# First attention units: extra matrix products in pauses, value products one step forward, and an earlier load of the first values

**Profile.** How to read it: one execution, slowest core, us unless ns; L and a number is a source line. 1 busy time by engine, 2 the same in 40 slices (tenths; PEclk the granted TensorE clock), 3 DMA queues, 4 the chain that set the end, 5 groups by cost and what they waited for, 6 DMA issues and landing times.

```text
span 934.8 us, 24784 instructions
## 1 busy us (share of the span) xinstructions
PE 883.0 (94%) x9803; PEld 760.0 (81%) x9803; DVE 536.1 (57%) x1008; ACT 341.7 (37%) x750; POOL 329.7 (35%) x347
## 2 busy tenths in 40 slices
PE   6878998999988799999999999999999999999998
PEld 3456777777777588888888888889999999999997
DVE  7988999999996754444444664444324242323331
ACT  6975787787775234210002321252010101111000
POOL 0226645652332799530004763676210202010100
PEclk9987999999999899999999999999999999999999
DMA  4777577567656887430004562562110102000001
GB/s 148 263 265 235 176 245 236 184 216 239 195 167 213 287 270 212 141 113 24 23 23 122 151 179 61 157 189 102 57 46 12 57 1 68 1 34 1 34 1 34
DMA packets 62939, 121.13 MB, mean 130 GB/s; under 512 B 11960, under 2 KB 22216, under 8 KB 60824
## 3 DMA queue, kind: packets, MB, share of 16 engines
q1 hardware_dynamic: 38664, 74.04, 23.8%
q10 hardware_dynamic: 18784, 30.56, 11.2%
q0 software_dynamic: 5424, 15.58, 5.2%
HBM read 93.25 MB, written 26.90 MB: 129 GB/s over the span
## 4 chain that ended last, share of the span: by engine, by line
PE 73%; issue 7%; DVE 7%; ACT 5%; DMA 3%; POOL 3%; DVEq 1%; ACTq 0%; SPq 0%; POOLq 0%
PE moe_banks L1583 24%; PE moe_banks L1504 14%; PE moe_banks L1538 13%; PE moe_banks L1600 8%; PE o_ps L685 4%; DVE pT L797 4%; PE s_ps L649 3%; PE moe_banks L1522 2%; POOL slots L1312 2%; DVE probs L785 2%; DMA bias_table<-staged 2%; ACT staged L185 2%; PE moe_banks L1486 1%; ACT hid L177 1%; DMA x_behind<-x_rows_by_tile,source 1%
## 5 line engine op out<-in xcount | busy, mean ns | idle before, releaser
L1312 POOL TENSOR_TENSOR slots<-x_tok,slots 128x512 fp32r<-128x512 f32 (+1 forms) x116 | 140.9, 1251 | 152.5 <-ACT slots L1403 152.4
L1583 PE MATMUL moe_banks<-yT,slots 128*128 128x384 f32 x1080 | 193.2, 334 | 0.0
L1583 PEld LDWEIGHTS moe_banks<-yT,slots 128*128 128x128 f32 x1080 | 187.9, 188 | 0.5
L1403 ACT CAST slots<-x_tok 128x512 fp32r<-128x512 f32 (+1 forms) x116 | 67.7, 602 | 242.1 <-PE moe_banks L1504 125.4
L1504 PE MATMUL moe_banks<-slots,xT 128*128 x600 | 145.7, 399 | 0.6 <-issue 0.6
L1538 PE MATMUL moe_banks<-slots,hT 128*128 x600 | 140.4, 390 | 0.9 <-POOL slots L1312 0.5
L1538 PEld LDWEIGHTS moe_banks<-slots,hT 128*128 128x128 f32 x600 | 112.5, 188 | 24.7 <-issue 1.5
L1504 PEld LDWEIGHTS moe_banks<-slots,xT 128*128 128x128 f32 x600 | 112.4, 191 | 24.2 <-issue 1.1
L839 ACT ACTIVATE probs<-probs,negmax 128x576 f32<-128x576 f32 x144 | 111.1, 772 | 53.2 <-DVE negmax L785 51.9
L785 DVE CUSTOM_DVE_ANT_0 probs<-s_ps,bias 128x576 f32<-128x576 f32 x144 | 103.4, 751 | 19.4 <-PE s_ps L649 14.4
L685 PE MATMUL o_ps<-pT,v_raw 32*64 32x160 f32 (+1 forms) x4608 | 97.5, 296 | 8.9 <-ACT x_tok L883 5.8
(11 more groups left out here) (186 smaller groups left out, 1016.6 us busy)
## 6 DMA issues: line engine op xcount, KB each, us to landing
x_tok<-in_moe_w ACTq DMA_DIRECT2D x96, 256.0 KB, 3.2
v_raw<-in_v SPq DMA_DIRECT2D x16, 1152.0 KB, 6.6
bias_table<-staged SPq DMA_DIRECT2D x36, 296.0 KB, 3.0
bias<-bias_table SPq DMA_DIRECT2D x32, 288.0 KB, 4.5
result_rows<-y SPq DMA_DIRECT2D x25, 256.0 KB, 2.0
q_raw<-in_q SPq DMA_DIRECT2D x16, 320.0 KB, 3.7
k_raw<-in_k SPq DMA_DIRECT2D x16, 288.0 KB, 3.5
x_tok<-in_moe_w ACTq DMA_DIRECT2D x24, 192.0 KB, 2.4
```

The costliest lines, as they stand in the source:

```text
L1312: nc.gpsimd.tensor_tensor(rest, raw(n, rows), near.bitcast(F32), ALU.subtract).then_inc(part_done(e, part)[0], 1)
L1403: nc.scalar.copy(near, raw(n, rows)).then_inc(near_done, 1)
L1583: last = nc.tensor.matmul(u_ps[m], final_weight(far, slots, m, d, a, f), yT[:, c, d, :], start=(d == 0 and k == 0), stop=(d == KD - 1 and ...
```

**Starting point.**

| what | value |
|---|---|
| time before, median of 3 runs (lowest to highest) | 937.43 us (936.78 to 937.46) |
| time of the profiled execution | 936.62 us |
| span of the profiled execution | 934.8 us |
| TensorE (matmul) busy | 883.0 us, 94% |
| VectorE busy | 536.1 us, 57% |
| ScalarE busy | 341.7 us, 37% |
| GpSimd busy | 329.7 us, 35% |
| mean granted TensorE clock | 0.987 |
| chain that ended last, TensorE's share | 73% |

**Computes.**

```python
def _attn_ref(q, k, v, w1, b1, w2):          # 4 batches, 8 heads, 576 positions, 64 wide
    scores = (1.0 / np.sqrt(D)) * np.matmul(q, k.transpose(0, 1, 3, 2))
    x = (psi_rel / psi_i)[..., None]          # log distance over log position
    h = np.maximum(x @ w1 + b1, 0.0)          # hidden width 32
    bias = h @ w2                             # one value per head and pair of positions
    scores = scores + bias.transpose(2, 0, 1)[None, :, :, :]
    attn = np.exp(scores - np.max(scores, axis=-1, keepdims=True))
    attn = attn / (np.sum(attn, axis=-1, keepdims=True) + 1e-09)
    return np.matmul(attn, v)
...
x = attn_out.transpose(0, 2, 1, 3).reshape(B * S, H * D)
x = _moe_ref(x=x, **moe)
return _moe2_ref(x=x, **moe2)                 # max of three products, then w_out
```

**Patch.** Between the score steps of unit (0, 0), and after the first scores of unit (0, 1), TensorE gets 3 or 5 matrix products of 128x128 on 128x512 whose result nobody reads. They go to a PSUM bank that the value products overwrite later. The value products of unit (0, 0) stand one score step earlier within unit (0, 1). The 1152 KB load of the first values is issued after step 16 of the bias stage, in the same queue as the stores of the bias table, and no longer behind the last bias tile. The loop body for heads 1 to 7 is the same in its order.

```diff
@@ sync engine, after a step of the bias stage
                 if s == 8:
                     sp.dma_start(gate_w[:], w_gate).then_inc(gate_w_in, 16)
+                if s == 16:
+                    load_values(sp, 0, 0)
@@ sync engine, after the bias stage
             for u in range(2):
-                load_values(sp, 0, u)
+                if u:
+                    load_values(sp, 0, u)
                 keys_queries(sp, 1, u)
@@ TensorE
-            def head(it, first):
+            def first_head():
+
+                for s in range(COMB):
+                    scores(0, 0, s + 1)
+                    if s == 0:
+                        pe.wait_ge(bias_sems["evacuated"], BIAS_STEPS - 1)
+                    unread(0, 3 if s < COMB - 1 else 5)
+                scores(0, 1, 0)
+                unread(0, 5)
+                pe.wait_ge(bias_sems["evacuated"], BIAS_STEPS)
+                pe.wait_ge(zeroed, 1)
+                for s in range(COMB):
+                    scores(0, 1, s + 1)
+                    if s + 1 < COMB:
+                        values(0, 0, VALUES[s + 1])
+
+            def unread(u, times):
+
+                for _ in range(times):
+                    nc.tensor.matmul(o_ps[:, QUADRANTS - 1, :], qT[u][0][:, 0:P], kT[u][0][:, 0:BANK], start=True, stop=True)
+
+            def head(it):
                 for u in range(2):
                     previous = (it, 0) if u else (it - 1, 1)
-                    if not (first and u == 0):
-                        scores(it, u, 0)
-                    if first and u == 1:
-                        pe.wait_ge(bias_sems["evacuated"], BIAS_STEPS)
-                        pe.wait_ge(zeroed, 1)
-                    if not first:
-                        values(it - 1, u, VALUES[COMB])
+                    scores(it, u, 0)
+                    values(it - 1, u, VALUES[COMB])
                     for s in range(COMB):
                         scores(it, u, s + 1)
-                        if s == 0 and not first:
+                        if s == 0:
                             outputs(it - 1, u)
-                        if s in VALUES and not (first and u == 0):
+                        else:
                             values(*previous, VALUES[s])
@@
-            head(0, True)
+            first_head()
             pe.wait_ge(turn_gate_in, 16)
             pe.wait_ge(gate_placed, 1)
             with pe.Fori(1, HEADS) as it:
-                head(it, False)
+                head(it)
```

**After the run.** The edit cost 0.54% of the run time.

The changed kernel takes 942.25 us (median of 7 runs, 940.34 to 946.31), the kernel before 937.47 us on the same chip. The ratio is 1.0054 with a 95% interval of 1.0039 to 1.0069: slower by about 5 us, where 2.1 us faster was forecast.

What follows compares the result with a forecast made beforehand. VectorE's work of about 3.0 us a step was to set the pace, with loop entry held by GpSimd's copy. The sum was 937.4 - 2.4 + 0.3 = 935.3 us, range 933.4 to 937.4.

Steps and rivals of the forecast that it cites:

- The clock part of the prediction: First units, about 64.7 to 80 us: unread products keep the clock at 1.00, saving at most 0.75 us per score step.
- the loop body and what follows repeat unchanged, so the lead should last to the end: From the loop start near 83.3 us to the kernel's end: the gain of about 2.4 us was to persist.
- +0.3 us: Bias stage, step 16: cost taken for the early 1152 KB value load, as DMA engines have gaps there.
- -2.4 us: Start of the loop: gain left of about 4 us, because TensorE enters only after the GpSimd copy ending at 83.0.
- the load's way to a slower end: Bias stage: the 1152 KB load holds the stores up for 4 us, giving 939.0 us; slower had chance 0.08.

**Why the prediction was wrong.**

**The main cause is the early load of the first values, and its cost was mis-sized by a factor of ten.** The prediction put it at 0.3 us, on the ground that the DMA engines have gaps at step 16 and that VectorE, which sets the pace of the bias stage, has work in hand. With the load alone added to the kernel before, the time rose from 937.67 to 940.95 us, by 3.3 us (0.37%, interval 0.24 to 0.50). Both grounds fail in the trace. The gaps were real but too small: the engines went from 72% busy (253 GB/s) between 34 and 43 us to 96 or 97% (323 and 330 GB/s). And the stage had little left in hand. Already in the kernel before, the store of the bias table that took 5.93 us had made ScalarE wait 1.97 us. Behind the value load a store took 6.03 us in the changed kernel and 7.79 us with the load alone, and left ScalarE without a free buffer: it waited 2.5 and 4.1 us, TensorE stood still for 2.5 and 3.2 us, and its granted clock then fell to a mean of 0.65 to 0.69 over the next 5 us (1.00 in the kernel before). A run of 24 products took 1.79 us there instead of 1.22. The second scores of unit (0, 0), the first head with the first two batches, came 2.9 to 3.0 us later, counted from TensorE's first product. With the load alone 1.7 us of this delay were left at the beginning of unit (2, 0), and the hand-over to the experts (from the outputs of unit (7, 0) to the first expert product) took 0.9 us more than in the kernel before; that part is one profile against one.

**The loss does not come from the queue; what is left is room on the DMA engines.** With the same load issued by ScalarE, in a queue without stores, one store took 8.6 us, ScalarE still waited 3.4 us for a store, TensorE idled 2.6 us, and the time was 940.86 us. The Trainium skill, DMA: Bandwidth & Descriptors, section Queues, rings and completion order, says that each DMA engine takes turns between the queues it has work for. By that rule alone a separate queue should have let the stores through sooner; the measured wait of 3.4 us shows that here it did not help enough.

**The clock part of the prediction was right where it acts.** It said that products in the pauses keep the clock at 1.00, that a score step then takes 1.06 us instead of 1.81, and that GpSimd's copy before the loop cuts the lead to about 2.4 us. With the unread products alone the first scores of unit (1, 0), the first of the loop, came 2.5 us earlier, counted from TensorE's first product (75.74 against 78.24), and TensorE's last wait before them was for that very copy. At the beginning of unit (2, 0) the lead was 2.7 us. In that kernel the clock was 1.00 only up to 74.4 us: a pause of 1.74 us without unread products was followed by a score step of 1.79 us.

**The step that failed there is "the loop body and what follows repeat unchanged, so the lead should last to the end".** The loop kept it: 167.5 us in every kernel. The hand-over to the experts gave it back, as far as single traces show. It takes 30.6 us in the kernel before and 33.0 us with the unread products alone, which end at 937.96 against 937.67 us (ratio 0.9992 to 1.0024): no gain. Over all traces it takes 32.9 to 33.4 us in the four kernels with unread products and 30.6 to 32.1 us in the four without. Behind the last outputs of the attention TensorE makes 13 filling products, whose result nobody reads, and with the unread products alone it ran out of them early, stood still for 2.9 us and fell to a mean clock of 0.65 over the next 8.4 us. This low clock alone does not explain the loss: with 21 filling products in place of 13 the pause before the routing fell from 2.9 to 0.75 us and the clock stayed at 1.00, but the hand-over took 33.4 us and the time was 938.37 us. What stretched there was transfers. A 256 KB weight chunk that ScalarE needs before it copies the last outputs was used 4.3 to 4.7 us after its issue in the four traces with unread products and 3.4 to 3.9 us after it in the four without. The first gather of expert rows was used 6.6 to 6.9 us after its issue with unread products, and 5.3 to 5.9 us without. The second gather does not divide the kernels in this way: it took 7.6 us in the kernel before, 7.9 to 9.0 us in the other three without, 9.5 us with the longer filling, and at most 7.2 us with 13 products, where the low clock had cost time instead (1.8 us more from the routing's first product to the first gather). Why these transfers take longer with a lead stays open; each hand-over is one profile.

**The value products one step forward were taken as a gain, and they are none.** The prediction let them fill pauses. Alone they measured 938.87 against 937.67 us (ratio 1.0000 to 1.0019): in the trace they led by 1.1 us at unit (1, 0) and by 0.9 us at unit (2, 0), and the hand-over took 1.5 us more. Together with the unread products they ran TensorE into a pause that the profile marks as issue (TensorE waits for nothing that the profile shows), in the middle of a run of equal products, of 2.59 us without the early load and 1.60 us with it, and a low clock behind it (0.69 and 0.62); with the load put back at its old place, the mark at unit (2, 0) is 105.14 us after the first product, against 103.82 with the unread products alone.

The profile shows nothing else that TensorE waited for there, and code loading is the likeliest reading. Eight such pauses in the value products, in seven of the traces, have one thing in common: TensorE goes on 2.3 to 2.7 us after a packet of the instruction queue began. One of them, of 2.37 us at 99.6 us in the changed kernel, found the DMA engines 3% busy, so a shortage of DMA room is not needed for it. The Trainium skill, Runtime: NRT & Kernel Launch, section Instruction fetch mechanics, states that code comes in blocks of 16 KiB through a queue of its own and that this is mostly hidden. The block size agrees with the trace (instruction queue: 49 packets, 0.80 MB, about 16 KB each); that it is hidden does not agree with the pauses, if code is what they wait for. No run here proves it: which engine a packet is for is not shown, and no run changed the code alone.

**The sum.** The ratios of the load alone (1.0037) and of everything else (1.0016) add up to that of the whole change (1.0054). Forecast were +0.3 us and -2.4 us; measured were +3.3 us and +1.8 us. The prediction did name the load's way to a slower end, with a cost of 4.0 us close to the measured 3.3, and gave it too little weight (0.08 for slower). It reckoned 939.0 us there because it kept the lead of 2.4 us, and the lead was gone, so 942.25 us lies beyond that too. It said of the DMA engines only that they have gaps at step 16, and did not ask how many buffers were free at that very step.

**What to carry to other kernels.**

Before a load is moved into an earlier stage, look at the DMA share of that stretch and at how long the stage's own stores take there: here a stage whose stores already took 5 to 6 us behind a tile load had no room for four times that tile, in either of two queues. The pause so made cost twice, since TensorE's clock was 0.65 to 0.69 behind it. Here a lead won early was worth only what the hand-over let through: compare the same marks, stage by stage, to the end before a gain is added to the total.

**What the runs showed of the hardware.**

The small input loads at the very start land at different times: VectorE's first use of one was at 5.32 us in the profiled execution before and at 7.50 us after, with the same code up to there, and TensorE's first products lay between 7.47 and 9.06 us in eight traces (the other six from 8.48 to 8.85).

Timeline of VectorE, the kernel before:

```profile
5.32 0.15 DVE L144 TENSOR_SCALAR nb<-b1c 128x1 f32<-128x1 f32 x1 [4.40 <-DMA b1c<-in_b]
```

The changed kernel:

```profile
7.50 0.15 DVE L144 TENSOR_SCALAR nb<-b1c 128x1 f32<-128x1 f32 x1 [6.59 <-DMA b1c<-in_b]
```

So 1.6 us of the difference between two single profiles arises ahead of the first changed instruction, and the marks of a stage must be counted from a common event. The kernel before has only this one trace, the earliest of the eight; its execution took 936.62 us, about 1 us below the median of 30 others (937.67), which fits a start that was early by chance but does not prove it.
